# The first chunk of the last layers split by token, and a TensorE loop with eight chunks in its body

**Profiler page.** How to read it: one execution, slowest core, us unless ns; L and a number is a source line. 1 busy time by engine, 2 the same in 40 slices (tenths; PEclk the granted TensorE clock), 3 DMA queues, 4 the chain that set the end, 5 groups by cost and what they waited for, 6 DMA issues and landing times.

```text
span 415.1 us, 12734 instructions
## 1 busy us (share of the span) xinstructions
PE 391.9 (94%) x5254; PEld 343.2 (83%) x5254; DVE 292.2 (70%) x562; ACT 216.2 (52%) x390; POOL 61.0 (15%) x79
## 2 busy tenths in 40 slices
PE   0799999999999999959999999999999999999997
PEld 0587788887888733429999999999999999999996
DVE  8667787778666574168778777877777787777773
ACT  4857687677743122374455444545454554545451
POOL 5323233423220000194000000000000000000000
PEclk9999999999999999997999999999999999999999
DMA  9999999999989899900000200200020020002002
GB/s 195 201 256 217 263 261 247 281 262 247 287 226 373 336 415 407 380 26 2 0 2 0 77 1 2 76 0 0 0 76 0 0 76 0 0 0 76 2 0 76
DMA packets 101752, 55.46 MB, mean 134 GB/s; under 512 B 90464, under 2 KB 95584, under 8 KB 100832
## 3 DMA queue, kind: packets, MB, share of 16 engines
q1 hardware_dynamic: 79888, 51.03, 41.9%
q10 hardware_dynamic: 21840, 4.13, 5.4%
HBM read 50.38 MB, written 4.72 MB: 133 GB/s over the span
## 4 chain that ended last, share of the span: by engine, by line
PE 93%; DVE 4%; issue 1%; ACT 1%; DVEq 0%; ACTq 0%
PE xy_bank L1382 8%; PE bank L1382 8%; PE bank L1383 8%; PE bank L1384 8%; PE xy_bank L1384 8%; PE xy_bank L1383 8%; PE xy_bank L1099 6%; PE bank L1051 4%; PE xy_bank L1090 4%; PE bank L1059 3%; PE pair_bank L1080 3%; PE bank L1107 3%; PE bank L1360 3%; PE pair_bank L1360 3%; PE pair_bank L1072 3%; PE bank L1064 2%
## 5 line engine op out<-in xcount | busy, mean ns | idle before, releaser
L1001 DVE TENSOR_SCALAR g_e<-g_e 128x512 f32<-128x512 f32 x96 | 43.5, 453 | 46.7 <-ACT g_e L664 46.7
L1382 PE MATMUL bank<-w_hi,g_hi 128*128 128x384 f32 x192 | 65.2, 340 | 3.4 <-DVE g_lo L1011 3.4
L1011 DVE TENSOR_TENSOR g_lo<-g_sb,g_hi 128x512 fp32r<-128x512 f32 x96 | 66.2, 689 | 0.1
L1383 PE MATMUL bank<-w_lo,g_hi 128*128 128x384 f32 x192 | 65.5, 341 | 0.0
L1382 PE MATMUL xy_bank<-w_hi,g_hi 128*128 128x384 f32 x192 | 65.2, 339 | 0.0
L1384 PE MATMUL bank<-w_hi,g_lo 128*128 128x384 f32 x192 | 64.7, 337 | 0.0
L1384 PE MATMUL xy_bank<-w_hi,g_lo 128*128 128x384 f32 x192 | 64.5, 336 | 0.0
L1383 PE MATMUL xy_bank<-w_lo,g_hi 128*128 128x384 f32 x192 | 64.5, 336 | 0.0
L668 ACT ACTIVATE g_hi<-g_sb 128x512 fp32r<-128x512 f32 x96 | 60.1, 626 | 1.7 <-DVE g_sb L1006 1.6
L664 ACT ACTIVATE g_e<-bank 128x512 f32<-128x512 f32 x48 | 28.6, 599 | 57.5 <-PE bank L1360 57.5
L664 ACT ACTIVATE g_e<-pair_bank 128x512 f32<-128x512 f32 x48 | 28.7, 598 | 49.2 <-PE pair_bank L1360 49.2
(11 more groups left out here) (188 smaller groups left out, 670.0 us busy)
## 6 DMA issues: line engine op xcount, KB each, us to landing
w_sb<-in_moe_w_dram SPq DMA_DIRECT2D x24, 512.0 KB, 5.6
w_sb<-in_moe_w_dram SPq DMA_DIRECT2D x17, 384.0 KB, 8.1
f_ring<-in_f_logit_dram SPq DMA_DIRECT2D x12, 384.0 KB, 5.5
q_ring<-in_q_dram SPq DMA_DIRECT2D x24, 192.0 KB, 4.4
k_ring<-in_k_dram SPq DMA_DIRECT2D x24, 192.0 KB, 4.7
w_sb<-in_moe_w_dram SPq DMA_DIRECT2D x3, 1536.0 KB, 10.9
v_ring<-in_v_dram ACTq DMA_DIRECT2D x21, 192.0 KB, 4.5
out_dram<-o_sb SPq DMA_DIRECT2D x5, 768.0 KB, 3.5
```

The costliest lines, as they stand in the source:

```text
L1001: dve.tensor_scalar(g_e[r][:], g_e[r][:], -1.0, 0.0, ALU.add, ALU.min).then_inc(low_done, 1)
L1011: dve.tensor_tensor(g_lo[r][:], g_sb[r][:], g_hi[r][:].bitcast(F32), ALU.subtract).then_inc(lo_done, 1)
L1382: pe.matmul(o, hi, w_hi[:, fc, :], start=fc == 0, stop=False)
L1383: pe.matmul(o, hi, w_lo[fc // (FC2 // 2)][:, fc % (FC2 // 2), :], start=False, stop=False)
```

**Timings so far.**

| what | value |
|---|---|
| median time of 3 runs | 418.06 us |
| the profiled execution: its time, its span | 416.81 us, 415.1 us |
| TensorE busy, share of the span | 391.9 us, 94% |
| VectorE busy | 292.2 us, 70% |
| ScalarE busy | 216.2 us, 52% |
| chain that ended last: TensorE, VectorE | 93%, 4% |
| attention loop of TensorE, from the chain | 16.8 us to about 138 us |
| last layers, from the first product with `w_out` | 186.31 us to the end |
| queue q8 (instruction): whole span | 13 packets, 0.21 MB |
| q8 from 0 to 42 us, from 42 to 146 us | 4 packets, 1 packet |

**Reference program.**

```python
for t in range(S):                                   # attention, B*H states of 48x48
    state = f[:, :, t, :, None] * state + np.einsum('bhd,bhe->bhde', k[:, :, t], v[:, :, t])
    y[:, :, t] = np.einsum('bhd,bhde->bhe', q[:, :, t], state)
...
logits = x @ phi                                     # 32 slots
slot_out[e] = np.maximum(slot_input[e] @ w1[e], 0.0) @ w2[e]
x = softmax(logits, 1) @ slot_out
...
h = x @ w_in                                         # 3072 x 2048
g = np.where(h > 0.0, h, np.exp(np.minimum(h, 0.0)) - 1.0)
return g @ w_out                                     # 3072 x 384
```

**Modification.** In the first group, the first chunk's exponential, ELU, `g_hi` and `g_lo` are each done in two halves of 256 tokens, so their semaphores count one more. For the first two chunks TensorE does the products with `g_hi` for all four tiles of tokens as soon as `g_hi` is there, and the four products with `g_lo` after them. ScalarE's last quarter of `w_hi` is put after the fourth chunk. TensorE's attention loop has three rounds of eight chunks.

```diff
+            def first_exponential(i):
+                cols = slice(HALF * i, HALF * i + HALF)
+                act.wait_ge(h_done, 1)
+                act.activation(g_e[0][:, cols], half[0][:, cols], ACT.Exp).then_inc(exp_done, 1)
+
+            def first_leading(i):
+                cols = slice(HALF * i, HALF * i + HALF)
+                act.wait_ge(g_made, i + 1)
+                act.activation(g_hi[0][:, cols], g_sb[0][:, cols], ACT.Copy).then_inc(hi_done, 1)
...
-            exponential(0, 0)
+            first_exponential(0)
+            first_exponential(1)
+            first_leading(0)
...
-                    leading(g, fc)
+                    if first and fc == 0:
+                        first_leading(1)
+                    else:
+                        leading(g, fc)
...
-                    if first and fc == 1:
+                    if first and fc == 3:
                         leading_w(3)
...
-            low(0, 0)
-            elu(0, 0)
+            for i in range(2):
+                cols = slice(HALF * i, HALF * i + HALF)
+                dve.wait_ge(exp_done, i + 1)
+                dve.tensor_scalar(g_e[0][:, cols], g_e[0][:, cols], -1.0, 0.0, ALU.add, ALU.min).then_inc(low_done, 1)
+                dve.wait_ge(exp_done, 2)
+                dve.wait_ge(low_done, i + 1)
+                dve.tensor_tensor(g_sb[0][:, cols], half[0][:, cols], g_e[0][:, cols], ALU.max).then_inc(g_made, 1)
+
+            def first_trailing(i):
+                cols = slice(HALF * i, HALF * i + HALF)
+                dve.wait_ge(hi_done, i + 1)
+                dve.tensor_tensor(g_lo[0][:, cols], g_sb[0][:, cols], g_hi[0][:, cols].bitcast(F32),
+                                  ALU.subtract).then_inc(lo_done, 1)
+
+            first_trailing(0)
...
-            with pe.Fori(0, NQ) as four:
-                for r in range(GR):
-                    chunk(four, r)
+            with pe.Fori(0, NQ // 2) as eight:
+                for i in range(2):
+                    for r in range(GR):
+                        chunk(2 * eight + i, r)
...
+            def leading_first(fc):
+
+                for t in range(TT):
+                    pe.wait_ge(hi_done, t // 2 + 1 if fc == 0 else fc + 2)
+                    hi = g_hi[fc][:, P * t:P * t + P]
+                    pe.matmul(bank[4 + t][:, 0:DM], hi, w_hi[:, fc, :], start=fc == 0, stop=False)
+                    pe.matmul(bank[4 + t][:, 0:DM], hi, w_lo[0][:, fc, :], start=False, stop=False)
+                for t in range(TT):
+                    pe.wait_ge(lo_done, t // 2 + 1 if fc == 0 else fc + 2)
+                    pe.matmul(bank[4 + t][:, 0:DM], g_lo[fc][:, P * t:P * t + P], w_hi[:, fc, :], start=False, stop=False)
...
-                    pe.wait_ge(lo_done, g * FC2 + fc + 1)
                     if first:
                         pe.wait_ge(wl_done, fc + 1)
+                    if first and fc < 2:
+                        leading_first(fc)
+                        hidden(g, fc + AHEAD)
+                        continue
+                    pe.wait_ge(lo_done, counted(g, fc))
```

More of the change, by code:

```diff
@@ L294, in build, with counted @@
         o_done, o_kept_v, o_kept_a, o_free = sem("o_done"), sem("o_kept_v"), sem("o_kept_a"), sem("o_free")
+        HALF = TOK // 2
+        def counted(g, fc):
+            return g * FC2 + fc + 2
         def groups(eng, body):
@@ L666, in leading @@
             def leading(g, fc):
-                act.wait_ge(g_made, g * FC2 + fc + 1)
+                act.wait_ge(g_made, counted(g, fc))
                 act.activation(g_hi[fc % DEEP][:], g_sb[fc % DEEP][:], ACT.Copy).then_inc(hi_done, 1)
@@ L999, in low @@
                 r = fc % DEEP
-                dve.wait_ge(exp_done, g * FC2 + fc + 1)
+                dve.wait_ge(exp_done, counted(g, fc))
                 dve.tensor_scalar(g_e[r][:], g_e[r][:], -1.0, 0.0, ALU.add, ALU.min).then_inc(low_done, 1)
@@ L1004, in elu @@
                 r = fc % DEEP
-                dve.wait_ge(low_done, g * FC2 + fc + 1)
+                dve.wait_ge(low_done, counted(g, fc))
                 dve.tensor_tensor(g_sb[r][:], half[r], g_e[r][:], ALU.max).then_inc(g_made, 1)
@@ L1009, in trailing @@
                 r = fc % DEEP
-                dve.wait_ge(hi_done, g * FC2 + fc + 1)
+                dve.wait_ge(hi_done, counted(g, fc))
                 dve.tensor_tensor(g_lo[r][:], g_sb[r][:], g_hi[r][:].bitcast(F32),
@@ L1029, in body @@
                         elu(g + 1, 0)
-                    trailing(g, fc)
+                    if first and fc == 0:
+                        first_trailing(1)
+                    else:
+                        trailing(g, fc)
                     if fc < 2 and not first:
```

**After the run.** Run time went up by 9.9%.

The changed kernel takes 465.21 us (median of 4 runs, 458.36 to 469.66) against 418.04 us before: a ratio of 1.0992, with a 95% interval of 1.091 to 1.1074. The ratio is taken over the two executions that were not disturbed (458.36 and 463.97 us), and the profiled one, 469.66 us with 467.9 us of span, is not among them.

The account below looks back on a forecast made before the run. TensorE was taken to set the end in both places, with 93% of the chain that ended last. 418.06 - 1.4 (loop) - 2.5 (last layers) = 414.2 us, range 412.4 to 418.0.

Parts of the forecast that it names:

- three fewer returns: Attention loop: three of five returns to the loop's start go, each about 0.7 us of TensorE time; -2.1 us.
- one gap while new code comes in: Attention loop: code of four more chunks must be fetched, one gap like the old first passage's 0.63 us; +0.7 us.
- -1.4 us: Attention loop, net: -2.1 us for returns saved and +0.7 us for fetching the added code.
- the other case: Attention loop: doubled body not held, fetched again each round; 419.7 us; a third of the chances, milder forms included.
- the slower side: Whole kernel at 419.7 us: 418.06 - 2.1 + 4.7 - 1, with some 30 packets refetched and a late clock.
- The last layers: Last layers: earlier first product, third chunk's begin near 190.5, not 193.59: -3.1 us, counted as -2.5 for the clock risk.
- The earlier start: Last layers: by halves, first half of `g_hi` at 183.8 and first product at 184.1, where TensorE began at 186.31.
- the 0.4 that was put for a half: Last layers, first chunk: each halved operation takes about 0.4 us, where a whole one takes 0.6 to 0.7 us.
- the clock did not stay full: Last layers: clock, 0.51 from 186.3 to 192 before, should mostly stay full; one time in four it falls, leaving about 1 us.

**Why the prediction was wrong.**

The prediction was 414.2 us (412.4 to 418.0); the kernel takes 465.21 us.

**The main cause.** The loop's doubled body no longer stays on TensorE, and its code is fetched again in every round, with TensorE waiting for it. The instruction queue carried 40 packets instead of 13. With the loop of eight chunks alone the kernel took 468.87 us, ratio 1.1195 (1.1123 to 1.1267); with the last layers alone, 417.24 us, ratio 0.9953. When the products of half the head pairs were left out, so that eight chunks made a smaller body, the queue carried 14 packets, none in the second and third rounds, and a return took 0.77 us; with a quarter left out it carried 34, and the returns took 4.49 and 5.52 us.

**How 27 packets cost 51.9 us.** Waits on issue in the loop are 20.6% of its 173.86 us in the chain, 35.8 us, where the old loop had 3.2% of 122.01 us, 3.9 us: 31.9 us more. TensorE's busy time grows by 19.8 us (118.42 to 138.23 us) for the same products, because its granted clock falls with the waits: 1.00 over the old loop, 0.86 over the new. In the changed kernel it was 1.00 in the 9.8 us before the first return's wait and 0.50 right after it, and the first 32 products after that return took 0.89 us, where unbroken work takes 0.38. The two terms make 51.7 of 51.9 us. Per further packet that is 1.2 us of waiting and 0.7 us of slower products.

**The step that failed: which case is the likeliest.** The prediction counted -2.1 us for three fewer returns and +0.7 us for one gap while new code comes in, as if the body of eight would stay like the body of four. It does not: that is the step that failed, and in place of -1.4 us the loop of eight alone cost 51.9 us. The same text named the other case, a body fetched again in each round, and kept it for the chances and not for the sum. The old loop had fetched 4 packets by 42 us and only one more by 146 us, so its body did stay; whether the doubled body would was not worked out. By the packets now measured that body is about 11 blocks of 16 KB: the loop of eight alone brought 11 in its second round and 11 in its third, so the whole body came again each time. The Trainium skill ("Runtime: NRT & Kernel Launch", Instruction fetch mechanics) gives TensorE 128 KiB, which is 8 such blocks. The runs agree with that figure without fixing it. The 27 further packets are one more half body and two more passages of the whole, so half a body is an estimated 27 / 5 = 5.4 blocks; with the 24 chunks written out, which is five more half bodies, 25 further packets came, 5.0 for each. With half the head pairs left out, the body that stayed had an estimated 6.4 blocks (one packet more than 5.4); with a quarter left out, the one that did not stay had about 8.8 (21 further packets and 5.4 blocks, over three passages).

**The price in that case was mis-sized too.** It was put at 4.7 us, from one gap of 0.63 us for the 4 packets of the old first passage, which gave 419.7 us for the slower side. It measured 31.9 us of waits and 19.8 us of slower clock. The old first passage was a poor sample: its gap of 0.63 us is 0.16 us per packet, and 1.2 us were measured. The clock also fell with the waits, and that sum had no term for it.

**Saved returns.** The 2.1 us for three fewer returns did not come. A return whose code was held cost 0.4 to 0.8 us (the old loop, and eight chunks with half the head pairs); the two left in the changed kernel, whose code was gone, cost 5.47 and 5.42 us. Yet the returns are the smaller part: with all 24 chunks written out, and not one return, the kernel still took 458.92 us, ratio 1.0926, its loop 41.2 us longer than the loop of four. The old loop took 19.4 us from one return to the next, an estimated 3.6 to 3.9 us for each of its 5.0 to 5.4 blocks; in the second and third rounds of the loop of eight alone the packets came 5.0 and 5.6 us apart on average. So TensorE used up its code faster than it came, with a return or without.

**Why a block is late.** It was not only the load on the DMA engines. With most loads of the attention left out and those of the experts' weights put behind the loop, the DMA share in the loop of eight fell from 0.74 to 0.12, and the loop still took 149.09 us, 27.1 us over the loop of four, and a return 3.11 us at a DMA share of 0.03. About half of the price belongs to the fetch and half to the data beside it, as far as one execution tells. At a return the packets show where: from the start of the first packet to the next product it was 3.2 us in the loop of eight alone, with its loads, and 3.2 us without most of them, of which the packet itself took about 1 us; with the loads it started 0.9 and 2.3 us after the last product, without them 0.0 and 0.7. What fills the rest of the 3.2 us no view shows. The Trainium skill ("Runtime: NRT & Kernel Launch", Instruction fetch mechanics) says that crossing a block's boundary is mostly hidden and that kernels prefer full unrolling; this kernel, written out, shows the contrary, and the measurement decides.

**The last layers.** The forecast was -2.5 us; with this part alone the ratio 0.9953 is -2.0 us (-0.3 to -3.6), and the trace shows 2.2: from the first hidden product to the third chunk's first product it is 9.71 us (182.73 to 192.44) in place of 11.90. The earlier start came about as argued, and two terms inside it were off. The first half of the ELU's `tensor_scalar` took 1.02 us instead of the 0.4 that was put for a half, so the first product came 3.09 us after the first hidden one, not 2.4. GpSimd was at `w_lo` then, and the later whole ones of 512 tokens, with GpSimd at rest, took 0.42; that GpSimd is the cause is not shown, for in the kernel before a whole one took 0.61 us beside the same work. And the clock did not stay full. With this part alone it was granted at 0.50 from 183.4 to 189.8 us in spite of the shorter idle time (1.37 us, was 3.41), so the first chunk's products ran at half speed; in the changed kernel it was 1.00 until the first product and 0.72 over the next 4.13 us, and the third chunk's first product came 9.67 us after the first hidden one, nearly the same.

**What to carry to other kernels.**

Before a hardware loop's body is made longer, count its code: if the instruction queue of the engine shows next to no packets after the loop's first round, the body is held, and doubling it can lose that at a stroke (here +51.9 us in the loop against 2.1 us hoped for). Here, where TensorE is the bottleneck, the held loop beat both a longer one and code written out: 419.8, 468.9 and 458.9 us. When waits are priced on TensorE, price the slower clock behind them as well.

**What the runs showed of the hardware that was not expected.**

- Between an estimated 6.4 and 8.8 blocks of 16 KB, TensorE stopped holding a loop's body; beyond that the whole body was fetched again each round, not only what is over (11 packets in the second round and 11 in the third, for a body of two halves of 5.0 to 5.4 blocks).
- With the DMA engines nearly idle (share 0.03), a return to code that was gone still waited 3.11 and 3.86 us. From the start of the first packet to the next product it was 3.2 us, and with busy DMA engines 3.2 to 4.7 us; the packet's own transfer took 0.9 to 1.0 us of the 3.2.
- In code written out, with no return at all, TensorE still outran its fetches: 38 packets, and 16.2% of 163.22 us in the loop's chain went to issue, 26.4 us.
